# Attention and two MLPs on one core: results of five steps made features-first and re-laid through DRAM

**Profile.** The page is one execution under the profiler, slowest core; times in us unless marked ns, Lnnn a source line. Parts: engine busy times, 40 slices in busy tenths (PEclk is TensorE's granted clock), DMA queues, the critical chain, the costliest instruction groups (busy, mean ns, idle before and its releaser), DMA issues.

```text
span 953.5 us, 23785 instructions
## 1 busy us (share of the span) xinstructions
PE 936.8 (98%) x10708; PEld 783.9 (82%) x10708; DVE 591.5 (62%) x895; ACT 318.8 (33%) x628; POOL 49.5 (5%) x38
## 2 busy tenths in 40 slices
PE   8889999999999999999999999999999999999998
PEld 6889888888888888888888888888888888888887
DVE  6778858856864876488448994445445444445443
ACT  5764552434253434524332321222122212112211
POOL 0000000000000000000007750000000000000000
PEclk7999999999999999999999999999999999999999
DMA  6871170052016103400015330010010100000000
GB/s 183 264 213 34 27 205 35 3 173 76 17 41 172 53 3 96 134 34 3 2 34 181 100 116 1 1 67 0 1 67 1 43 25 0 34 1 1 34 1 33
DMA packets 19028, 59.75 MB, mean 63 GB/s; under 512 B 2448, under 2 KB 2960, under 8 KB 18928
## 3 DMA queue, kind: packets, MB, share of 16 engines
q1 hardware_dynamic: 18928, 58.25, 19.6%
HBM read 48.80 MB, written 9.44 MB: 61 GB/s over the span
## 4 chain that ended last, share of the span: by engine, by line
PE 86%; DMA 1%; ACT 1%; DVE 0%; issue 0%; DVEq 0%; ACTq 0%
PE banks L1042 39%; PE banks L1058 38%; PE banks L920 4%; PE banks L972 1%; PE banks L988 1%; PE banks L947 1%; PE banks L933 1%; DMA A<-in_r_dram 1%; PE banks L1000 1%; PE banks L1076 0%; ACT A L480 0%; ACT Yt L500 0%; DVE A L678 0%; DVE S L714 0%; DVE S L716 0%
## 5 line engine op out<-in xcount | busy, mean ns | idle before, releaser
L1058 PE MATMUL banks<-gh,wsp 128*128 128x512 f32 (+1 forms) x1236 | 392.9, 375 | 0.2 <-DVE gl L791 0.2
L1058 PEld LDWEIGHTS banks<-gh,wsp 128*128 128x128 f32 x1236 | 228.1, 188 | 41.6 <-DVE gl L791 0.4
L1058 PE MATMUL banks<-gl,wsp 128*128 128x512 f32 (+1 forms) x618 | 230.4, 373 | 0.0
L796 DVE SCALAR_TENSOR_TENSOR pos<-pos,banks 128x512 f32<-128x512 f32 x96 | 66.0, 688 | 174.9 <-ACT pos L550 174.9
L550 ACT ACTIVATE pos<-banks,three 128x512 f32<-128x512 f32 x96 | 66.3, 690 | 286.8 <-PE banks L1042 286.8
L1042 PE MATMUL banks<-xh_even,wsp 128*128 128x512 f32 (+1 forms) x672 | 154.2, 365 | 0.9 <-ACT xh_even L506 0.5
L780 DVE SCALAR_TENSOR_TENSOR pos<-neg,minus_slopes,pos 128x512 f32<-128x512 f32 (+1 forms) x112 | 84.7, 756 | 110.0 <-ACT pos L541 109.6
L1042 PE MATMUL banks<-xh_odd,wsp 128*128 128x512 f32 x576 | 148.6, 393 | 0.0
L1058 PEld LDWEIGHTS banks<-gl,wsp 128*128 128x128 f32 x618 | 116.4, 188 | 19.8
L1042 PEld LDWEIGHTS banks<-xh_even,wsp 128*128 128x128 f32 x672 | 113.7, 188 | 20.9 <-ACT xh_even L506 1.1
L1042 PEld LDWEIGHTS banks<-xh_odd,wsp 128*128 128x128 f32 x576 | 106.6, 188 | 22.1
(11 more groups left out here) (75 smaller groups left out, 659.1 us busy)
## 6 DMA issues: line engine op xcount, KB each, us to landing
stage<-in_w_dram SPq DMA_DIRECT2D x32, 384.0 KB, 3.2
K<-in_k_dram SPq DMA_DIRECT2D x12, 448.0 KB, 3.9
W<-in_w_dram SPq DMA_DIRECT2D x12, 448.0 KB, 4.1
R<-in_r_dram SPq DMA_DIRECT2D x12, 448.0 KB, 6.8
KU<-in_k_dram SPq DMA_DIRECT2D x11, 448.0 KB, 4.6
A<-in_r_dram SPq DMA_DIRECT2D x11, 448.0 KB, 5.1
V<-in_v_dram SPq DMA_DIRECT2D x12, 384.0 KB, 6.3
xin<-x_dram SPq DMA_DIRECT2D x6, 768.0 KB, 4.8
```

The lines of the kernel that those rows point to most:

```text
L796: nc.vector.scalar_tensor_tensor(out=pos[:, j], in0=pos[:, j], scalar=6.0, in1=psum[i % HR], op0=ALU.min, op1=ALU.mult).then_inc(g_ready, 1)
L1058: last = nc.tensor.matmul(psum[YBANK + window][:, 0:n], w_[a][:, window * 128:(window + 1) * 128], g_[b], start=(f == 0 and j == 0), stop= ...
```

**Starting point.**

- median of 3 runs: 957.42 us (956.79 to 958.15)
- the profiled execution, its own time: 955.41 us
- its span in the trace: 953.5 us
- TensorE busy: 936.8 us, 98% of the span
- VectorE busy: 591.5 us, 62%
- ScalarE busy: 318.8 us, 33%
- mean granted clock of TensorE: 0.992 of full speed
- chain that ended last: TensorE 86%, ScalarE 1%, DMA 1%

**Task.**

```python
# attention: r, k, v, w are (4, 8, 768, 48), u is (8, 48), all float32
for t in range(S):
    cur = einsum('bhd,bhe->bhde', u[None] * k[t], v[t])
    y[:, :, t] = einsum('bhd,bhde->bhe', r[t], state + cur)
    state = w[t][:, :, :, None] * state + einsum('bhd,bhe->bhde', k[t], v[t])
x = y.transpose(0, 2, 1, 3).reshape(3072, 384)
# first MLP, 384 -> 2048 -> 384
h = x @ w_in;   x = (maximum(h, 0) + alpha * minimum(h, 0)) @ w_out
# second MLP, 384 -> 2048 -> 384
h = x @ w2_in;  out = (h * clip(h + 3, 0, 6) / 6) @ w2_out
```

**Patch.** For steps 1 to 5 the two operands of each result matmul change places: the values (or the state) are the stationary operand, 48 columns wide, the scores (or R) are the moving one, 64 columns, and the sums come out as features by tokens. ScalarE copies the two banks of a group to a new buffer `Yf`. SyncE writes it with four DMAs to a scratch in DRAM, waits until they have landed, and reads it back with one DMA as 128 features by 3 by 256 tokens. ScalarE and VectorE split the group from there, in one instruction each. The six transposes of each group of these steps, 60 in all, are gone; step 0 is as before. The two `y` visits move from half slots 20 and 23 to 19 and 21, the `t` visits (now without TensorE) from 22 and 25 to 24 and 25. SyncE takes the write and the read of a group between the load of RU and those of V and R for that group of the next step. A scratch for dynamic DMAs is set smaller.

```diff
-    AT_STEP = (-5, -4, 0, 5, 7, 10, 12, 14, 15, 16, 18, 20, 22, 23, 25)
+    AT_STEP = (-5, -4, 0, 5, 7, 10, 12, 14, 15, 16, 18, 19, 24, 21, 25)
+    def turned_by_pe(c):
+        return c < 1
+    MOVED = range(1, NC)
...
+            Yf = sbuf(attention, "Yf", [128, 2, NQ, 2, TB])
+            x32 = sbuf(attention, "x32", [128, KW, 256])
...
             @block_.sync
+                def move_y(c, g):
+                    by_feature = y_mid[g].rearrange("(a q e) (b i) -> a b e q i", a=2, q=NQ, b=2)
+                    for a in range(2):
+                        sp.wait_ge(yt_ready, y_copied(c, g) - 1 + a)
+                        if a == 0 and c > 1:
+                            sp.wait_ge(x_read[g], 16 * (c - 1))
+                        for half in range(2):
+                            sp.dma_start(by_feature[a, a ^ half], Yf[HB * half:HB * half + D, a].rearrange("p q m i -> p q (m i)")
+                                         ).then_inc(y_written, 16)
+                    sp.wait_ge(y_written, 64 * (moved_at(c, g) + 1))
+                    if c > 1:
+                        sp.wait_ge(xl_ready, x_split(c - 1, g))
+                    else:
+                        sp.wait_ge(x_filled, 2)
+                    sp.dma_start(moved_x(g), y_mid[g].rearrange("(k p) i -> p k i", p=128)).then_inc(x_read[g], 16)
...
-                        for g in BOTH:
+                    for g in BOTH:
+                        if c < NC:
                             load_ru(c, g)
+                        if N in MOVED:
+                            move_y(N, g)
+                        if c < NC:
                             load_v(c, g)
                             load_r(c, g)
...
             @block_.scalar
+                def keep_y(c, g):
+                    result_filled(act, c, g)
+                    act.wait_ge(y_written, 64 * moved_at(c, g))
+                    for a in range(2):
+                        src = psum[pair_banks(c, None)[a]][0:PP].rearrange("p (m q i) -> p q m i", m=2, q=NQ)
+                        nc.scalar.copy(Yf[0:PP, a], src).then_inc(yt_ready, 1)
+
+                def split_moved(c, g):
+                    act.wait_ge(x_read[g], 16 * c)
+                    nc.scalar.copy(x_group(xh, c, g), moved_x(g)).then_inc(xh_ready, 1)
...
             @block_.vector
+                def low_moved(c, g):
+                    dve.wait_ge(xh_ready, x_split(c, g))
+                    nc.vector.tensor_tensor(x_group(xl, c, g), moved_x(g), x_group(xh, c, g).bitcast(f32),
+                                            ALU.subtract).then_inc(xl_ready, 1)
...
             @block_.tensor
                     def to(p, a, b):
                         rows = TB * (b ^ a)
-                        return psum[at[a]][rows:rows + TB, p * D:(p + 1) * D]
+                        if turned_by_pe(c):
+                            return psum[at[a]][rows:rows + TB, p * D:(p + 1) * D]
+                        return psum[at[a]][rows:rows + D, p * TB:(p + 1) * TB]
+
+                    def product(p, a, b, tokens, features, start):
+                        first, second = (tokens, features) if turned_by_pe(c) else (features, tokens)
+                        return nc.tensor.matmul(to(p, a, b), first, second, start=start, stop=True, skip_group_check=True)
...
                 def visit(c, x):
+                    if x[0] == "t" and not turned_by_pe(c):
+                        return
...
-    nc = _bacc.Bacc("TRN2", target_bir_lowering=False, num_devices=1)
+    nc = _bacc.Bacc("TRN2", target_bir_lowering=False, num_devices=1, dynamic_dma_scratch_size=2048)
```

More of the change, by code:

```diff
@@ L4, with attention_then_two_mlps @@
 from concourse import mybir
-def attention_then_two_mlps(nc, r, k, w, v, u, masks_in, eye, w1, w2, alpha, x1, out):
+def attention_then_two_mlps(nc, r, k, w, v, u, masks_in, eye, w1, w2, alpha, y_mid, x1, out):
     f32 = mybir.dt.float32
@@ L37, in attention_then_two_mlps @@
     AT_FIRST = (0, 4, 7, 10, 13, 14, 15, 16, 18, 20)
-    AT_SECOND = (-8, -6, 0, 4, 8, 11, 13, 14, 15, 16, 19, 21, 22, 24, 25)
-    AT_STEP = (-5, -4, 0, 5, 7, 10, 12, 14, 15, 16, 18, 20, 22, 23, 25)
+    AT_SECOND = (-8, -6, 0, 4, 8, 11, 13, 14, 15, 16, 18, 19, 24, 21, 25)
+    AT_STEP = (-5, -4, 0, 5, 7, 10, 12, 14, 15, 16, 18, 19, 24, 21, 25)
+    def turned_by_pe(c):
+        return c < 1
+    MOVED = range(1, NC)
     UNITS = [(0, (0,)), (0, (1,))] + [(c, BOTH) for c in range(1, NC)] + [(c, BOTH) for c in range(NC)]
@@ L98, in low_at, with y_copied, x_split, moved_at @@
         return (8 if l == LV - 2 else 10) if g else 4
+    def y_copied(c, g):
+        return 6 * c + 3 * (g + 1) if turned_by_pe(c) else 6 + 4 * (c - 1) + 2 * (g + 1)
+    def x_split(c, g):
+        return 4 * c + 2 * (g + 1) if turned_by_pe(c) else 4 + 2 * (c - 1) + g + 1
+    def moved_at(c, g):
+        return 2 * (c - 1) + g
     def added_at(c, g, b):
@@ L120, in attention_then_two_mlps @@
         st_filled, yt_ready, x_filled = sem("st_filled"), sem("yt_ready"), sem("x_filled")
+        y_written, x_read = sem("y_written"), [sem("x_read_0"), sem("x_read_1")]
         xh_ready, xl_ready = sem("xh_ready"), sem("xl_ready")
@@ L220, in x_cols, with moved_x, x_group @@
             return x[c % 2][:, :, (2 * g + n) * C:(2 * g + n + 1) * C]
+        def moved_x(g):
+            return x32[:] if g else Yt[:].rearrange("p n k i -> p (n k i)").rearrange("p (k i) -> p k i", k=KW)
+        def x_group(x, c, g):
+            return x[c % 2][:, :, 2 * g * C:2 * (g + 1) * C]
         def turned(bank):
@@ L247, in emptied @@
             elif kind == "y":
-                engine.wait_ge(yt_ready, 6 * c + 3 * (g + 1))
+                engine.wait_ge(yt_ready, y_copied(c, g))
             else:
-                engine.wait_ge(xl_ready, 4 * c + 2 * (g + 1))
+                engine.wait_ge(xl_ready, x_split(c, g))
         with nc.Block() as block_:
@@ L520, in after @@
                         copy_kk(c, x)
+                    elif x[0] == "y" and turned_by_pe(c):
+                        copy_y(c, x)
                     elif x[0] == "y":
-                        copy_y(c, x)
+                        keep_y(c, x[2][0])
+                    elif x[0] == "t" and turned_by_pe(c):
+                        copy_x(c, x)
                     elif x[0] == "t":
-                        copy_x(c, x)
+                        split_moved(c, x[2][0])
                 def width(i):
@@ L766, in after @@
                         next_state(c, x)
+                    elif kind == "t" and turned_by_pe(c):
+                        low_x(c, x)
                     elif kind == "t":
-                        low_x(c, x)
+                        low_moved(c, gs[0])
                 def split_lo(f):
@@ L880, in bank_free @@
                     else:
-                        at = STEP.index(x)
-                        emptied(pe, c, STEP[at - 1]) if at else emptied(pe, c - 1, SECOND[-1] if c == 1 else STEP[-1])
+                        of_step = [y for y in STEP if y[0] != "t" or turned_by_pe(c)]
+                        at = of_step.index(x)
+                        before = STEP[-2] if c - 1 in MOVED else SECOND[-1] if c == 1 else STEP[-1]
+                        emptied(pe, c, of_step[at - 1]) if at else emptied(pe, c - 1, before)
                 def idle(columns, bank):
@@ L971, in results @@
                             keys = slice(TB * b, TB * (b + 1))
-                            last = nc.tensor.matmul(to(p, a, b), A[keys, 8 * g + p, a, :],
-                                                    V[keys, 8 * g + p, D * a:D * (a + 1)],
-                                                    start=(p == 0), stop=True, skip_group_check=True)
+                            last = product(p, a, b, A[keys, 8 * g + p, a, :], V[keys, 8 * g + p, D * a:D * (a + 1)], p == 0)
                         if (p, pieces) == (7, others):
@@ L987, in results @@
                             state = S[HB * a:HB * a + D, n, at_p * D:(at_p + 1) * D]
-                            last = nc.tensor.matmul(to(p, a, b), block(R, a, 8 * g + p, b), state,
-                                                    start=False, stop=True, skip_group_check=True)
+                            last = product(p, a, b, block(R, a, 8 * g + p, b), state, False)
                     last.then_inc(st_filled, 1)
@@ L1014, in visit @@
                         results(c, x)
-                    else:
+                    elif turned_by_pe(c):
                         turn_y(c, x)
@@ L1025, in hidden @@
                     if f == 0 and N < N1:
-                        pe.wait_ge(xh_ready, 4 * c + 2 * (gs[-1] + 1))
+                        pe.wait_ge(xh_ready, x_split(c, gs[-1]))
                     elif f == 0:
@@ L1037, in hidden @@
                         if f == 0 and b == "lo" and N < N1:
-                            pe.wait_ge(xl_ready, 4 * c + 2 * (gs[-1] + 1))
+                            pe.wait_ge(xl_ready, x_split(c, gs[-1]))
```

(4 more changed lines are left out.)

**Effect.** Change in run time: +2.4%.

The changed kernel takes 979.89 us (median of 4 runs, 977.42 to 982.73), against 957.11 us for the kernel before beside it: a ratio of 1.0241, 95% interval 1.0219 to 1.0263. It is slower by 2.4%, where 952 us was forecast. The profiled execution has a span of 978.3 us, 24.8 us more than before.

What follows compares the result with a forecast made beforehand. TensorE's order of work, busy for 98% of the span, was taken to set the end. 957.4 - 7.8 (turning visits) - 1.5 (result matmuls) + 4 (waits) = 952.1 us; 952 us expected, within 945 to 962, faster 0.60.

Steps and rivals of the forecast that it cites:

- Removed transposes: Ten turning visits leave TensorE in steps 1 to 5, 0.78 us each, 7.8 us less in all.
- The swapped result matmuls: On TensorE, 64 moving columns cost no more than 48; narrower weights save 0.15 us a visit, 1.5 us in all.
- The length of the trip: Copy 1.2, write 3.2, read 3.2 and split 0.8 us: 8.4 us alone, fitting TensorE's two and a half tiles.
- only about 1 us of waiting on each: In steps 1 to 4, next step's V, R and RU queue ahead of the write: 4 us added in all.
- the strongest contrary case: Second group's write takes 6.8 us behind loads, x 3.5 us late in four steps: 962 us; slower given 0.30.
- a window of 9.5 us: TensorE's two and a half tiles, 3.8 us each, from second group's results to the next unit's first hidden tile.

**Why the prediction was wrong.**

952 us was forecast and 979.9 us came, 2.4% slower than before (1.0219 to 1.0263), outside the range of 945 to 962 us.

**Main cause.** The results of a group's attention reach the next MLP unit by a write to DRAM and a read back, and in steps 1 to 4 they came 8.4, 3.2, 4.4 and 3.9 us after TensorE had nothing else to do. The write stood behind loads in SyncE's queue. With the write and the read of both groups put ahead of the loads of V and R and of the second group's RU for the next step, and nothing else changed, the kernel took 961.3 us in place of 979.9, and the waits of steps 2 to 4 went to 0, 0 and 1.0 us. With the write and the read left out (the results then do not reach the MLPs), it took 957.0 us. So the trip's lateness, with the half clock behind the waits, cost 23 us, and of these 18.6 us hung on what stood ahead of it in SyncE's queue.

**Removed transposes: nearly right in four steps, wrong in step 1.** The prediction took 0.78 us for each of the ten turning visits and 0.15 us for each result visit, 9.3 us in all. From y visit to y visit steps 2 to 4 take 86.5 us without a wait, against 88.0 us before: 1.5 us for two turning visits and two result visits, where 1.9 us was forecast. In step 1 nothing of it was left, and the kernel with the write and the read left out was only 0.8 us faster than the one before (957.0 against 957.8), within the noise.

**The swapped result matmuls: right that they are not dearer, half the gain.** 64 moving columns in place of 48 cost no more: a visit takes 2.21 us against 2.28 us. The gain per visit was 0.07 us and not 0.15.

**The length of the trip: right when alone, badly wrong behind the loads.** The prediction had 8.4 us for copy, write, read and split. In step 5, which has no loads, it is 8.6 us from the end of the second group's results (503.6) to the end of the split (512.2), and no wait follows. In steps 1 to 4 the prediction saw the loads of V, R and RU queued ahead and still put only about 1 us of waiting on each, 4 us in all; the waits measured 19.9 us. In step 4 the write took 8.9 us from its first issue to the read's, against 3.5 us in step 5, and the whole trip 14.4 us (410.5 to 424.9). That is the step that failed: the price was named as the strongest contrary case (the write behind the loads for their full time, x 3.5 us late in four steps), and the forecast did not take it. Its own numbers would have given it: with the 6.8 us that a load between its neighbours takes in place of 3.2 us for the write, the trip is 1.2 + 6.8 + 3.2 + 0.8 = 12.0 us against a window of 9.5 us, a wait of 2.5 us and not 1. The window itself was taken too short: a tile takes 4.1 us, not 3.8, and the window measures 10.4 us (503.6 to 513.9 in step 5), so that error worked the other way. The Trainium skill (DMA: Bandwidth & Descriptors, "Queues, rings and completion order") says that SyncE owns one ring on each DMA engine and that an engine consumes a ring's descriptors in order. By that rule a write's descriptors start behind those of the loads issued before it; the trace agrees: behind 1.28 MB of loads the write's first packet started 5.1 us after its issue, with none ahead after 0.8 us.

**Step 1 was taken to be like the others.** Its visits share a unit of 256 tokens, in which a tile takes 2.2 us, so that the window of two and a half tiles is 5.6 us (134.7 to 140.3). With these half slots no order of the queue fits an 8.6 us trip into that: with the write and the read ahead of the loads, step 1 still waited 3.8 us. Even with the write and the read left out, TensorE was idle for 5.2 us more than before from the last result visit of step 0 to the first of step 2 (8.65 against 3.42 us): waits for VectorE's state and for the split, and two gaps of 1.6 and 1.4 us without a releaser. The earlier half slots are the likely cause of the waits; no run moved them alone. With step 1 done in the old way (transposes, old operand order and half slots), the changed kernel took 969.3 us in place of 979.9.

**The clock was left out.** The forecast had no term for it. Around the waits of steps 1, 3 and 4 the granted clock was 0.50, that is 1.2 GHz in place of 2.4, and it stayed there for 4.6, 6.1 and 4.9 us after the matmuls went on; behind the 3.2 us wait of step 2 it was 1.00. Step 3 took 93.8 us, 4.4 us of it the wait; the rest, 89.4 us, is 2.9 us more than the same step without a wait (86.5). In step 4 it is 2.6 us more (93.05 - 3.93 - 86.5), in step 1 about 2 us (91.7 us less the wait of 8.4 and 2.5 of gaps is 80.8; without the trip 83.0 less 1.0 and 3.0 is 79.0). With 15 more matmuls (3.4 us), whose sums nobody reads, put into the waits the clock stayed at 1.00 in steps 3 and 4, and these steps took 3.1 and 3.5 us less, of which 2.8 and 3.0 us go with the clock and the rest with a shorter wait. The Trainium skill (TensorE: Matmul & The Clock Gate, "Part 1: The HAM clock gate") has TensorE at 1.2 GHz when idle and at 2.4 GHz when busy; the traces agree with the two levels, 0.50 and 1.00.

**The sum.** In the traces, the kernel with the write and the read left out has a span of 952.7 us and the changed one 978.3, 25.6 us more. 18.9 us of it are the waits (8.4 + 3.2 + 4.4 + 3.9, less the 1.0 us that step 1 waits also without them) and about 7.5 us the half clock; the gaps without a releaser are 0.5 us less and the start 0.4 us shorter, which makes 25.5 us. (Their medians lie 22.9 us apart; a single execution is often 2 us off the median.) The forecast was 5.3 us less than before, and the span came out 24.8 us longer, so it missed by 30.1 us: 15.9 us more of waits (19.9 against 4), about 7.5 us of half clock (against nothing), and nearly 7 us of the gain of 9.3 us that was not there, most of it in step 1. With step 1 done in the old way and the write and the read ahead of the loads, the kernel took 952.4 us, ratio 0.9962 (0.9946 to 0.9979). It is near the number forecast, but that is no support for the forecast: it is another kernel, in which the write does not stand behind those loads and step 1 does not go through DRAM.

**What stays open.** The gaps of 0.9 to 1.6 us inside a visit of step 1 and at one place of step 2's levels, for which the trace shows no releaser, are in the changed kernel, in that with the write and the read left out and in that with them ahead of the loads, but not in those with the wait filled by matmuls or with step 1 alone in the old way; with step 1 in the old way and the write and the read ahead of the loads there is one of 1.2 us at another place. What makes them was not tested. Nor was it parted what the earlier half slots, the swapped operands and the larger copies each do in step 1.

**What to carry to other kernels.**

Before work of TensorE is turned into a trip through DRAM, lay its whole length (copy, write, read, split) against the window between the last producer and the first consumer, in the shortest unit of the kernel, and count the bytes that stand ahead of it in the same queue at the rate that the trace shows. Put a transfer that the critical engine will wait for ahead of loads that have time: here the order of SyncE's issues alone was worth 18.6 us. In the changed kernel the waits of 3.9, 4.4 and 8.4 us had a second cost of 2 to 3 us each behind them, at half the clock. Where work is moved to an earlier place in the program, check that what it needs is ready there too, again in the shortest unit.

**What the runs showed of the hardware.**

- The write of 384 KB in 768 rows of 512 bytes, in four DMAs, took 3.5 us from its first issue to the read's issue when nothing stood ahead of it, and 8.9 us behind 1.28 MB of loads, with its first packet 0.8 and 5.1 us after the issue; the read back of the second group landed after 3.1 to 3.7 us in the five steps.
- A wait of 3.2 us left the clock at 1.00; in the same kernel waits of 3.9, 4.4 and 8.4 us took it to 0.50, and it came back 4.6 to 6.1 us after the matmuls went on. With the write and the read ahead of the loads, the wait of 3.8 us in step 1 had the half clock too.
- Fifteen matmuls of 512 columns, whose sums nobody reads, shortened two steps by 3.1 and 3.5 us, 2.8 and 3.0 us of it by keeping the clock up, and lengthened by 3.3 us a step that had no wait.
- The fp32 result matmuls did not get dearer with 48 stationary and 64 moving columns in place of 64 and 48: those of the values took 18.1 ns each against 19.8, those of the state 20.5 ns against 20.6.
- The last 24 of the 768 packets of one write started at 402.3, just as a 16 KB packet of the instruction queue (400.6 to 402.3) ended, while the others were under way by 401.6; the read that waited for the write was issued at 403.7. That the one held up the other was not tested.
